# The second mixture's tile table made behind VectorE's loop over the tiles instead of inside it

**Trace summary.** How to read it: one execution, slowest core, us unless ns; L and a number is a source line. 1 busy time by engine, 2 the same in 40 slices (tenths; PEclk the granted TensorE clock), 3 DMA queues, 4 the chain that set the end, 5 groups by cost and what they waited for, 6 DMA issues and landing times. The chain is left out here.

```text
span 2408.0 us, 45919 instructions
## 1 busy us (share of the span) xinstructions
PE 2136.0 (89%) x13061; PEld 1795.7 (75%) x13062; DVE 1132.3 (47%) x2902; ACT 744.3 (31%) x1398; POOL 608.1 (25%) x629
## 2 busy tenths in 40 slices
PE   5999999999639999998999999999899089999996
PEld 2567666676429888888888889888888078889885
DVE  1245433444434554555545555455554246554553
ACT  1222232222113333333333343333433024332331
POOL 0031233311521332222332222332223102111111
PEclk7999999999859999999999999999899589999998
DMA  8866787777421211211112121211112023232311
GB/s 238 240 190 182 223 216 210 198 186 205 118 71 42 67 56 48 79 37 60 52 52 70 46 70 43 67 58 46 45 32 84 15 80 107 86 98 87 100 45 45
DMA packets 171122, 240.25 MB, mean 100 GB/s; under 512 B 21099, under 2 KB 141632, under 8 KB 170479
## 3 DMA queue, kind: packets, MB, share of 16 engines
q1 hardware_dynamic: 119471, 166.73, 24.1%
q0 software_dynamic: 29760, 50.81, 6.8%
q10 hardware_dynamic: 21632, 20.45, 3.0%
HBM read 137.75 MB, written 126.64 MB: 110 GB/s over the span
## 5 line engine op out<-in xcount | busy, mean ns | idle before, releaser
L1333 PE MATMUL mix_p_o<-mix_w_hi,mix_h_hi 128*128 128x256 f32 x1855 | 538.1, 290 | 14.1 <-DVE mix_rows L1264 6.5
L1333 PE MATMUL mix_p_o<-mix_w_lo,mix_h_hi 128*128 128x256 f32 x1832 | 517.1, 282 | 0.0
L1333 PE MATMUL mix_p_o<-mix_w_hi,mix_h_lo 128*128 128x256 f32 x1832 | 515.9, 282 | 0.0
L1047 POOL DMA_INDIRECT region<-mix_rows,mix_next_idx x168 | 164.2, 977 | 824.4 <-DVE mix_rows L1262 774.7
L1051 POOL DMA_INDIRECT out<-mix_rows,mix_out_idx x252 | 246.4, 978 | 476.0 <-DVE mix_rows L1264 402.8
L1333 PEld LDWEIGHTS mix_p_o<-mix_w_hi,mix_h_hi 128*128 128x128 f32 x1855 | 350.6, 189 | 21.0 <-issue 8.7
L1333 PEld LDWEIGHTS mix_p_o<-mix_w_hi,mix_h_lo 128*128 128x128 f32 x1832 | 346.1, 189 | 2.4
L1333 PEld LDWEIGHTS mix_p_o<-mix_w_lo,mix_h_hi 128*128 128x128 f32 x1832 | 345.2, 188 | 0.0
L444 POOL DMA_INDIRECT region<-rows,idx x192 | 192.2, 1001 | 485.2 <-issue 485.2
L1108 ACT ACTIVATE mix_h_hi<-mix_p_h 128x512 fp32r<-128x512 f32 x252 | 150.6, 598 | 368.0 <-PE mix_p_h L1312 366.4
L1312 PE MATMUL mix_p_h<-mix_x_hi,mix_w_hi 128*128 128x512 f32 (+1 forms) x504 | 210.9, 418 | 52.2 <-DVE mix_h_lo L1222 39.4
(11 more groups left out here) (174 smaller groups left out, 3047.6 us busy)
## 6 DMA issues: line engine op xcount, KB each, us to landing
mix_xin<-region SPq DMA_DIRECT2D x65, 520.0 KB, 3.7
stage<-w SPq DMA_DIRECT2D x32, 1024.0 KB, 5.3
stage<-x_t SPq DMA_DIRECT2D x48, 416.0 KB
a_dram<-a_out SPq DMA_DIRECT2D x48, 416.0 KB
c_dram<-c_out ACTq DMA_DIRECT2D x104, 192.0 KB, 2.2
rows<-c_dram SPq DMA_DIRECT2D x48, 416.0 KB
b_in<-a_dram SPq DMA_DIRECT2D x16, 768.0 KB, 9.2
region<-zero_rows SPq DMA_DIRECT2D x16, 520.0 KB, 3.2
```

The costliest lines, as they stand in the source:

```text
L1047: pool.indirect_dma_start(out=region[1], out_offset=bass.IndirectOffsetOnAxis(ap=next_idx[:, par, n:n + 1], axis=0), in_=rows[:, par, n], ...
L1333: mm = nc.tensor.matmul(p_o[n % 2][:, 0:D], h[:, f, tok], w[:, at], start=(f == 0 and i == 0), stop=(f == chunks - 1 and i == len(products ...
```

**Timings so far.**

| | before |
|---|---|
| median of three runs | 2416.59 us |
| the profiled execution's own time | 2409.77 us |
| its span | 2408.0 us |
| mean granted TensorE clock | 0.937 |
| PE busy | 2136.0 us (89%) |
| DVE busy | 1132.3 us (47%) |
| ACT busy | 744.3 us (31%) |
| POOL busy | 608.1 us (25%) |
| DMA queue q14, instruction | 243 packets, 1.99 MB |

**Task.**

```python
x = irfft(rfft(x, axis=1) * F, n=S, axis=1).reshape(B * S, D)      # B, S, D = 8, 2496, 256
x = gate_w * (np.maximum(x @ w1[e], 0.0) @ w2[e])                  # e = argmax(x @ w_gate), 8 experts, F = 1024
skip_score = x @ w_skip                                            # second mixture
do_compute = skip_score > 0
out[do_compute] = xc + gate_w * (np.maximum(xc @ w1[e], 0.0) @ w2[e])
out[~do_compute] = x
```

**Change tried.** The call of `make_table` leaves VectorE's `finish`, which stands in the loop over the tiles, and stands behind the loop. TensorE's `turn_table` likewise leaves its `finish` and stands behind its loop. Both functions, their operations and their semaphores are the same.

```diff
--- before.py
+++ after.py
@@ -1286,9 +1286,9 @@
                 place_next(last, last & 1)
                 dve.sem_inc(passed, 1)
 
+            tiles(dve, lambda s, w, kord: step(s, w, kord, s - 1 if first else None), finish if first else None)
+            if first:
                 make_table(dve, nc, k, 1, table_buf, p_table, table_step, tiles_known, table_turned)
-
-            tiles(dve, lambda s, w, kord: step(s, w, kord, s - 1 if first else None), finish if first else None)
 
         @block.tensor
         def _(pe):
@@ -1442,7 +1442,6 @@
                 gate_logits(last, NB - 2)
                 gate_logits(last, NB - 1)
                 rank(last)
-                turn_table(pe, nc, k, table_buf, p_table, tiles_known, table_turned)
 
             def run(s):
                 with pe.If(coming_value < IDLE):
@@ -1458,6 +1457,8 @@
                     pe.nop()
 
             each(pe, run)
+            if first:
+                turn_table(pe, nc, k, table_buf, p_table, tiles_known, table_turned)
 
 
 def lay_out(inputs):
```

**After the run.** The kernel now needs 3.1% less time.

| | before | after |
|---|---|---|
| median | 2415.85 us (four runs) | 2343.28 us (four runs, 2330.76 to 2355.31) |
| the profiled execution's own time | 2409.77 us | 2355.31 us |
| first mixture, from its first transpose to the last row operation of its last tile | 1164.0 us | 1111.4 us |
| from there to the second mixture's first high part | 65.1 us | 38.4 us |
| from there to the end of the span | 478.5 us | 479.6 us |

The ratio is 0.9692, with a 95% interval of 0.9636 to 0.9748: 72.6 us faster by the medians. The profiled execution after is the longest of the four; the filter, which the change doesn't touch, took 23.7 us more in it, at a granted clock of 0.87 in place of 0.90. In the two stretches that the change touches 52.6 and 26.7 us went away.

A forecast was written before the change was run, and what follows sets the result against it. VectorE alone was taken to set the time where the change acts, its idle passes spent on jumps to code that must be brought in. Sum: 2416.6 - 9.6 (idle passes) - 3 (tiles) = 2404 us; range 2360 to 2417 us.

The forecast's parts named there:

- What bounds the kernel there: First mixture's end: VectorE alone sets the time, 39.3 of 56.56 us idle behind its last operation, four idle passes 9.6 us apart.
- The order gives nothing: First mixture's end: table's chained operations take the same time in either place; VectorE's passes and table only change order; no gain.
- What changes is the length of that hop: VectorE's idle passes: the hop over the finish, about 2.4 us, becomes nearly free, 4 x 2.4 = 9.6 us.
- three jumps: VectorE's idle pass: word to other branch about 3.3 us, hop over the finish 2.4, back to the loop's start 3.2.
- the hop over the finish: VectorE's jump past its finish code, about 2.4 us per idle pass; the same hop ends each of 42 tiles.
- 3 us on tiles: First mixture's 42 tiles: the same hop, shortened, is worth little there, 3 us in all.
- one jump back: VectorE's tiles: 4.5 us idle each against 1.1 in the second mixture; the 3.4 us difference read as about one such jump.
- If the shorter loop also kept its start at hand: VectorE's loop: up to 36 us more on tiles and 12 us on passes; chance three in ten.
- The strongest way to the other side: First mixture's end: hop costs the same whatever its length, table made last delays the barrier by its turn; 2418 us.

**Why the prediction was wrong.**

**The cause of the result.** The change made the kernel 72.6 us faster because VectorE's loop over the tiles stays in place and is no longer brought in again on each of its 46 passes. The kernel had 243 instruction packets and has 18 after: 225 fewer, or about five a pass. From 845 to 1850 us, over some 36 tiles, 182 came before and none after. What decides it is where the loop's two ends lie. By the kernels tried, its 279 instructions began at most 17 ahead of a border between blocks of code and ended a few behind another, so that it touched four blocks; with the table's code out of it, 221 instructions are left, and they touch three. Neither the table's new place in time nor TensorE's move matters. With TensorE's move alone the kernel took 2411.63 us against 2411.91, and with VectorE's alone 2346.27. The kernel before, its table still in the loop and only its loop's code moved 57 instructions later by unused code ahead of it, took 2331.08 us against 2403.58, as much gain as from the change. Moved by 127 (2409.81 us, ratio 0.9945) and by 255 (2414.33 us, ratio 1.0001) the same kernel is as slow as before (2420.76), while 17 gave 2351.67. That rules out borders 256 instructions apart; that they lie 128 apart rests besides on the packets, which are 8.2 KB each and number 243, 244 and 245 with 0, 127 and 255 instructions put ahead. That at most three such blocks stay in place is inferred from these eleven kernels and not measured by itself.

**What bounds the kernel there: right.** The prediction said that VectorE alone sets the end of the first mixture, by four idle passes 9.6 us apart in which it brings in code. Before, VectorE did come last to the barrier, at 1928.4 us, and each such pass had five instruction packets. After, they are 1.8 us apart, and the stretch from the last row operation to the second mixture fell from 65.1 to 38.4 us.

**The order gives nothing: right.** It held that the table takes the same time before or behind the idle passes. In the kernel before, its table in the loop and the loop moved by 57 instructions, the way from the last placed token to the second mixture is 28.9 us, and 28.9 us after the change.

**"What changes is the length of that hop": the step that failed.** The prediction split a pass into three jumps, of 3.3, 2.4 and 3.2 us, and let the change shorten only the hop over the finish, worth 4 x 2.4 us on idle passes and 3 us on tiles, 12.6 us in all. (By its own rows the first is 4.09 - 0.7 = 3.4 us, which leaves 2.3 us for the hop; nothing hangs on it.) Jumps don't cost by their length. With the table made behind the loop and 28 unused operations put into the loop, the kernel still took 2342.55 us, and with 56 2418.18 us: either the whole loop stays at hand and every jump in it is cheap, or a pass pays for all. The clue was in the same rows: the idle of 4.5 us per tile against 1.1 us in the second mixture was taken for "one jump back", unrelated to the change.

**"If the shorter loop also kept its start at hand": the case that came, given three in ten and sized too small.** It was priced at up to 48 us on top, so 2356 us, and in full lay below the range, which ended at 2360: a case with a chance of three in ten belongs inside. Its cause was not the shortness that the prediction gave: the kernel before keeps its long loop at hand too, once that is moved by 57 instructions. And its terms were too small to reach the 2343.28 us. Its tiles were put at up to 36 us on top of 3, and the 38.0 us that TensorE waited did vanish; but its matmuls were also 14.6 us less busy, at a granted clock of 0.99 in place of 0.98, and the tiles gave 52.6 us. The passes were put at 12 us on top of 9.6, and the stretch gave 26.7 us. It could have given more: behind VectorE the barrier now waits for GpSimd's drain.

**The strongest way to the other side,** a hop that costs the same whatever its length with the table's turn delaying the barrier, 2418 us, did not come: VectorE waited 0.41 us for TensorE's turn behind the loop, as it did inside it.

The Trainium skill says of this, in "Runtime: NRT & Kernel Launch", section "Instruction fetch mechanics", that a taken branch to code outside a window of two pages of 16 KiB stalls until the page is fetched. By that rule the mechanism is the one that the runs show. By an estimate from the page's size, 256 instructions, a loop of 279 that touches three pages at its old place touches two when moved by 127 and should be fast, but that kernel took 2409.81 us with 244 packets; the measurement decides against pages of 256 instructions here.

**What to carry to other kernels.**

Where a loop's passes show idle time on "issue" at every jump and the instruction queue has several packets a pass, ask first how many blocks of code the loop touches, and count the engine's instructions in it; code in a rarely taken branch counts as much as code that runs. Moving such code out of the loop, or moving the loop's start by a few instructions, can then be worth far more than its own time; the gain is a step, so a small edit anywhere ahead of the loop can also take it away. The short loop is the safer of the two: with borders every 128 instructions only a loop of 258 or more can touch four blocks, and the one of 221 was fast at both places tried.

**What the runs showed of the hardware.**

- Code ahead of a loop changes the loop's speed. Moving a loop of 279 instructions by 17 or 57 took the kernel to ratios of 0.975 and 0.968, by 127 and 255 to 0.995 and 1.000.
- A loop that stays in place is not brought in again: 36 tiles passed without one instruction packet, where the kernel before had 182. An idle pass took 1.8 us in place of 9.6.
- GpSimd's drain at the end of a block that scatters by indirect DMA took 9.04 us in the first mixture and 6.92 us in the second, the same in all eleven kernels. It begins only when GpSimd has left its own loop, so it can lie behind all else.
- The filter, the same in all kernels, took 698.0 to 729.8 us in the profiled executions at granted clocks of 0.91 to 0.86. It parts kernels that are otherwise alike: the six with 18 packets have spans of 2325.8 to 2358.5 us, and 1626.8 to 1629.4 us without the filter.
